# Attention: the tail tile's transposes and copies set between the two score tiles of the next second quarter

### What does this kernel compute?

```python
scores = scale * np.matmul(q, k.transpose(0, 1, 3, 2))      # 4 batches, 8 heads, 576 x 576, head_dim 64
scores = scores + bias.transpose(2, 0, 1)[None, :, :, :]
scores = scores - np.max(scores, axis=-1, keepdims=True)
attn = np.exp(scores)
attn = attn / (np.sum(attn, axis=-1, keepdims=True) + 1e-09)
return np.matmul(attn, v).astype(np.float32)
# then: x = attention output as [2304, 512]; MLP of 2048; mixture of 8 experts (softmax over tokens and over slots)
```

### Which lines change?

In the second quarter (p == 1) of each unit but the first, the tail tile's transposes on TensorE, and its copies on VectorE, are issued behind the first score tile of the quarter (tile 2) and ahead of the second (tile 3); they were behind both. ScalarE's order is the same. Nothing is computed otherwise.

```diff
@@ -742,14 +742,15 @@ tensor_step
         if u < UNITS:
             score(2 * p)
+        if p == 1 and u > 0:
+            turn(u - 1, TAIL_TILE)
+            turn_fifth(u - 1, TAIL_TILE)
+        if u < UNITS:
             score(2 * p + 1)
         if p == 0 and u > 0:
             turn(u - 1, 6)
             turn(u - 1, 7)
             turn_fifth(u - 1, 7)
-        if p == 1 and u > 0:
-            turn(u - 1, TAIL_TILE)
-            turn_fifth(u - 1, TAIL_TILE)
         if p > 0 and u < UNITS:
             turn(u, 2 * p - 2)
             turn(u, 2 * p - 1)
@@ -796,14 +797,15 @@ vector_step
         if u < UNITS:
             negate(2 * p)
+        if p == 1 and u > 0:
+            take(u - 1, TAIL_TILE)
+            take_fifth(u - 1, TAIL_TILE)
+        if u < UNITS:
             negate(2 * p + 1)
         if p == 0 and u > 0:
             take(u - 1, 6)
             take(u - 1, 7)
             take_fifth(u - 1, 7)
-        if p == 1 and u > 0:
-            take(u - 1, TAIL_TILE)
-            take_fifth(u - 1, TAIL_TILE)
         if p > 0 and u < UNITS:
             take(u, 2 * p - 2)
             take(u, 2 * p - 1)
```

### What does the profiler show before the change?

How to read it: one execution, slowest core, us unless ns; L and a number is a source line. 1 busy time by engine, 2 the same in 40 slices (tenths; PEclk the granted TensorE clock), 3 DMA queues, 4 the chain that set the end, 5 groups by cost and what they waited for, 6 DMA issues and landing times. The chain is left out here.

```text
span 817.2 us, 13705 instructions
## 1 busy us (share of the span) xinstructions
PE 771.6 (94%) x5264; PEld 626.8 (77%) x5264; DVE 463.8 (57%) x956; ACT 315.2 (39%) x653; POOL 177.0 (22%) x112
## 2 busy tenths in 40 slices
PE   6879999999999999999999999999999999998776
PEld 2338878787877777899999999999899999984323
DVE  7997767766676766776544544443443353445223
ACT  7966565656665756342211211211111121133212
POOL 6774345434553350010100100100010000000000
PEclk9999999999999999999999999999999999999997
DMA  6899444246226301610100100010000017681999
GB/s 199 250 342 337 186 157 149 77 146 213 77 106 202 108 18 53 192 41 1 39 1 1 39 2 1 0 39 1 1 1 0 1 52 256 214 304 33 353 352 318
DMA packets 52480, 99.26 MB, mean 121 GB/s; under 512 B 6208, under 2 KB 22336, under 8 KB 50368
## 3 DMA queue, kind: packets, MB, share of 16 engines
q1 hardware_dynamic: 52416, 98.39, 36.1%
HBM read 82.97 MB, written 15.41 MB: 120 GB/s over the span
## 5 line engine op out<-in xcount | busy, mean ns | idle before, releaser
L988 ACT ACTIVATE g_hi<-g 128x384 fp32r<-128x384 f32 x96 | 50.5, 526 | 302.9 <-DVE g L953 302.9
L949 DVE TENSOR_SCALAR neg<-h,alpha 128x384 f32<-128x384 f32 x96 | 59.3, 618 | 181.6 <-PE h L914 181.2
L820 ACT ACTIVATE prob<-prob,nmax 128x576 f32<-128x576 f32 x128 | 98.9, 773 | 94.9 <-DVE nmax L770 94.8
L770 DVE CUSTOM_DVE_ANT_0 prob<-scores,bias 128x576 f32<-128x576 f32 x128 | 91.6, 753 | 67.7 <-PE scores L698 53.8
L914 PE MATMUL h<-x_hi,w_in_hi 128*128 128x384 f32 x384 | 129.7, 338 | 0.0
L914 PE MATMUL h<-x_hi,w_in_lo 128*128 128x384 f32 x384 | 129.0, 336 | 0.0
L914 PE MATMUL h<-x_lo,w_in_hi 128*128 128x384 f32 x384 | 129.0, 336 | 0.0
L929 PE MATMUL y<-w_out_hi,g_hi 128*128 128x512 f32 x288 | 112.5, 391 | 0.0
L929 PE MATMUL y<-w_out_hi,g_lo 128*128 128x512 f32 x288 | 112.1, 389 | 0.0
L929 PE MATMUL y<-w_out_lo,g_hi 128*128 128x512 f32 x288 | 112.1, 389 | 0.0
L698 PE MATMUL scores<-k_hi,q_st 128*128 128x288 f32 x336 | 97.0, 312 | 3.3 <-DVE nmax L770 2.2
(11 more groups left out here) (151 smaller groups left out, 1227.9 us busy)
## 6 DMA issues: line engine op xcount, KB each, us to landing
expert_weights<-moe_w_dram SPq DMA_DIRECT2D x24, 1024.0 KB, 7.9
qk_raw<-qk_dram SPq DMA_DIRECT2D x16, 1184.0 KB, 5.7
expert_weights<-moe_w_dram SPq DMA_DIRECT2D x16, 512.0 KB, 9.2
bias_rows<-out_sb SPq DMA_DIRECT2D x24, 288.0 KB, 4.3
v<-v_dram SPq DMA_DIRECT2D x16, 320.0 KB, 2.9
bias<-bias_rows SPq DMA_DIRECT2D x16, 288.0 KB, 3.3
x_raw<-inverses SPq DMA_DIRECT2D x12, 384.0 KB, 5.1
out_dram<-xx SPq DMA_DIRECT2D x18, 256.0 KB, 3.7
```

The source lines that it names most:

```text
L770: dve.tensor_tensor_reduce(out=self.prob_of(s).rearrange("p (a b) -> p a b", a=2), in0=self.scores[n % 2][:, :, 0:HALF], in1=ak.bias[:, s] ...
L820: act.activation(self.prob_of(s), self.prob_of(s), ACT.Exp, bias=self.nmax[:, k:k + 1], scale=-1.0, accum_out=keep.total[:, u % 2, col:col ...
L949: dve.tensor_scalar(self.neg[n % 2][:], bank, 0.0, keep.alpha[:, f:f + 1], ALU.min, ALU.mult).then_inc(self.neg_made, 1)
L988: act.activation(self.g_hi[n % 3][:], self.g[n % 2][:], ACT.Copy).then_inc(self.g_hi_made, 1)
```

### How long did it take before?

| | |
|---|---|
| median of 3 runs | 820.01 us (818.77 to 820.04) |
| profiled execution, its own time | 818.93 us |
| its span | 817.2 us |
| TensorE busy | 771.6 us (94%) |
| TensorE weight load busy | 626.8 us (77%) |
| VectorE busy | 463.8 us (57%) |
| ScalarE busy | 315.2 us (39%) |
| granted TensorE clock, mean | 0.987 of full speed |

### Did it help?

Run time stayed within half a per cent, down by 0.29%.

| | before | after |
|---|---|---|
| median | 819.67 us (815.76 to 822.47, 22 runs) | 817.27 us (814.73 to 819.55, 22 runs) |
| profiled execution, its own time | 818.93 us | 816.58 us |
| its span | 817.2 us | 814.8 us |

The ratio is 0.9971 with a 95% interval of 0.9959 to 0.9984: faster by 2.4 us, between 1.3 and 3.4 us. The forecast was 0.8 us, in the right direction; 817.27 us lies just outside its range, which began at 817.6.

A forecast was written before the change was run, and what follows sets the result against it. TensorE was taken to bound the kernel where the change acts; 7 units gaining 0.38 us and 8 losing 0.23 us gave -2.7 + 1.8 = -0.8 us, from 820.0 to 819.2 us, range 817.6 to 821.8.

The forecast's parts named there:

- TensorE bounds this stretch, and only its gaps count: Second quarter of a unit: TensorE's queue runs nearly without a gap, VectorE waits for score tiles 26 times, 53.8 us.
- The gap ahead of tile 1's transposes goes, 0.82 us where VectorE copies the tail, 0.32 us where ScalarE does: Tile 1's transposes: their wait for the tail's bank closes; the ScalarE case is 0.22 us plus some 0.1 us.
- A new gap opens ahead of the tail's transposes in every unit, and costs 0.44 us where VectorE copies the tail and 0.55 us where ScalarE does: Behind score tile 2: tail transposes wait for tile 6's bank to be copied, which score tile 3 covered before.
- VectorE's negation comes later, but off the path: VectorE's second negation: up to 1.6 us later behind the tail's copies and reciprocal, absorbed by about 2 us idle.
- Sum: seven units gain 0.38 us each, eight lose 0.23 us each: Units 1 to 15: -2.7 + 1.8 = -0.8 us, from 820.0 to 819.2 us.
- The strongest way to slower, new gaps in all units and only the waits by VectorE given back: All 15 units: 7.4 us of new gaps, only 4.5 us back, 822.9 us; chance of slower by over 0.2%: 0.18.

### Why was the prediction wrong in size?

One unit of the attention is one pair of heads of one batch, with eight score tiles (0 to 7) and a tail tile. TensorE transposes the probabilities of the tiles into two banks in turn; the tail tile gets the bank that tile 6 of its own unit had, and tile 1 of the next unit gets it after the tail. A bank is free when VectorE or ScalarE has copied it.

The main cause, stated outright: the change makes the kernel faster, by 2.4 us as measured and by 1.9 us in the part of the trace that it touches, because in the seven units whose preceding tail tile VectorE copies, the wait of tile 1's transposes for the tail's bank (0.82 to 0.91 us in the rows read) goes, and the new wait that comes in its place, of the tail's transposes for the bank of tile 6, is shorter (0.39 us in four of these units, 0.49 us in three). With the change in these seven units alone the kernel took 816.29 us where before took 819.46, and its trace has 3.4 us less in the first halves of the units, all of what these units gave in the whole change. (The first half of a unit is counted from the first weight load of its first score tile to that of its fifth. It holds both quarters in which the tail tile's new place is felt.)

- *TensorE bounds this stretch, and only its gaps count*: right that TensorE bounds it, and nearly right on the gaps: what changes is the gaps of its weight loads and, by 0.02 to 0.07 us a place, the pace of its work beside them. VectorE's busy time hardly moves (463.8 to 464.8 us).
- *The gap ahead of tile 1's transposes goes, 0.82 us where VectorE copies the tail, 0.32 us where ScalarE does*: right. Both are gone from the timeline, and the stretch from tile 0's transposes to the weighing of the values is shorter by 0.88 and 0.28 us on average. The 0.82 us were read from one unit; in the three where the next pair of heads begins it was 0.91 us. These two errors nearly cancel (7 x 0.06 - 8 x 0.04 = 0.1 us).
- *A new gap opens ahead of the tail's transposes in every unit, and costs 0.44 us where VectorE copies the tail and 0.55 us where ScalarE does*: this is the term that was mis-sized. The delay itself came as forecast. The tail's first load comes 0.95 us behind that of score tile 2 in the unit read and 1.06 us where ScalarE copies, and the score tile itself takes 0.51 us of it, which leaves 0.44 and 0.55 us (in the three of the seven units where the next pair of heads begins it is 0.55 us too). What failed is that the whole delay was charged as cost. From the first load of score tile 2 to that of tile 0's transposes, which holds the new gap and the same work as before, the seven units grew by 0.39 us and the eight by 0.46 us on average. Over all 15 units that is 6.5 us where 7.5 were charged, and the 1.0 us between them is more than the whole gain forecast. The rows show where the rest came back: behind the wait the tail's four transposes take 0.39 us from their first load to that of the fifth transposes, where in the kernel before they took 0.43 to 0.46; and score tile 3, now behind short transposes, takes 0.51 us, where right behind another score tile it took 0.53 to 0.55. That the gap is a wait for tile 6's copy was shown by copying tile 6 earlier in the changed kernel: the gap went, and the first half of a unit with the tail on ScalarE fell from 8.37 to 8.05 us. With the tail on VectorE nothing was won (8.31 and 8.36 us on average), because a wait of 0.38 us for the copy of the fifth bank took its place.
- *VectorE's negation comes later, but off the path*: right that it stays off the path: the second halves of the units stay at 7.96 us. It comes later than the 1.6 us said, though: against the start of the unit by 2.3 us where VectorE copies the tail and by 2.1 us where ScalarE does. VectorE still stands idle for 1.6 and 1.9 us before the next quarter, so there was room.
- *Sum: seven units gain 0.38 us each, eight lose 0.23 us each*: the trace has a gain of 0.49 and a loss of 0.18 us, so about -3.4 + 1.5 = -1.9 us in place of -2.7 + 1.8 = -0.8 us. The sum was a small difference of two large terms, and an error of 0.1 us in a term, taken 7 or 8 times, was as large as the result.
- *The strongest way to slower, new gaps in all units and only the waits by VectorE given back*: did not happen; the small gap of 0.22 us where ScalarE copies the tail was a real loss and came back. (The new gaps as forecast sum to 7 x 0.44 + 8 x 0.55 = 7.5 us, where this way counted 7.4.)

With the terms as the trace has them the sum is 820.0 - 1.9 = 818.1 us, which lies in the forecast range of 817.6 to 821.8. The rest of the way to 817.27 us is no term of this sum: the forecast started from a median of three runs, 820.01 us, where 22 runs of the same kernel have 819.67; and the last 0.5 us are within the interval of the difference, 1.3 to 3.4 us. No second cause is needed for them, and none is excluded at that size. In the two profiled executions, the first unit, untouched by the change, had a clock of 0.61 for 4 us before and 1.00 after, and took 1.4 us less after; the experts at the end had the lower clock after, in a stretch that took 1.0 us longer. The range should have been wider on both sides for that alone. The forecast also gave 0.60 to a time within 0.2% and 0.22 to one faster by more; measured was 0.29% faster (0.16 to 0.41%).

The two halves of the change are not equal partners. VectorE's order alone (the tail's copy between the two negations, TensorE as before) has 4.5 us less in the first halves and a median of 816.97 us: the tail's copy comes earlier and TensorE gets no new wait. TensorE's order alone took 833.97 us, 14.5 us slower, with 13.8 us more in the first halves, as VectorE then reaches the tail behind a score tile that itself came later. Added to VectorE's order, TensorE's order costs 2.6 us in the first halves (122.6 to 125.2 us). So the gain comes from VectorE's half, and TensorE's half costs in either company; 1.9 us is what is left of the 4.5. The medians of the whole change and of VectorE's half (817.27 and 816.97 us) are too close to show this; the traces do.

On weight loads the Trainium skill ("TensorE: Matmul & The Clock Gate", section "Step-by-step: what each phase is for") says that a load is pulled ahead of matmuls in flight, while the matmuls keep their order. This case's trace agrees: in the undisturbed stream of the kernel after the transposes' loads start at 272.23 us, while a matmul of the score tile runs from 272.22, and their own matmuls at 272.35; behind a wait the two start at 271.00 and 271.03. So a wait shows longer on the load's row than on the matmul's (0.50 and 0.30 us where ScalarE copies the tail, 0.39 and 0.19 us where VectorE does). The stretch around them grew by 0.46 and 0.39 us on average, so here the load's row is the closer measure of the cost.

### What carries over to other kernels?

When work is moved forward in the queue of the engine that bounds, list for each buffer who has it now and when that one is done: the move trades the wait behind the work for one ahead of it, and here it was the other engine's order alone that gave the gain without a new wait. When a forecast is a difference of repeated terms, read each term in every kind of unit, and give the range the error of a term times its count. To judge changes below the scatter of whole runs, compare the same stretch of the two traces, from start to start of the same instruction.

### What was not expected of the hardware?

One and the same kernel moves by several microseconds from run to run, and mostly with the granted clock: 815.64 to 824.48 us in 29 runs of the kernel before, with a correlation of -0.93 to the mean clock. In a single profile the dip can sit in a stretch that a change does not touch: the first unit took 13.53 us with a clock of 0.61 over 4 us, and 12.09 us without the dip. And the tail's four transposes, released from a wait, ran faster than in an undisturbed stream: 0.39 us from their first load to the next group's, against 0.43 to 0.46, so that a gap cost a little less than it showed.
